# First chunk's attention: normalisation on GpSimd, the maximum ahead of the sums, four places for probabilities

**Profiler page.** How to read it: one execution, slowest core, us unless ns; L and a number is a source line. 1 busy time by engine, 2 the same in 40 slices (tenths; PEclk the granted TensorE clock), 3 DMA queues, 4 the chain that set the end, 5 groups by cost and what they waited for, 6 DMA issues and landing times.

```text
span 910.0 us, 14462 instructions
## 1 busy us (share of the span) xinstructions
PE 891.0 (98%) x5040; PEld 846.9 (93%) x5040; DVE 477.5 (52%) x1146; ACT 393.2 (43%) x978; POOL 83.9 (9%) x68
## 2 busy tenths in 40 slices
PE   6799999999999999999999999999999999999998
PEld 5799999999999999999999889998999999999997
DVE  6755555545555554555323555545545545545543
ACT  5566444433433343434345534434433434434433
POOL 2254300000000000000256400000000000000000
PEclk9999999999999999999999999999999999999999
DMA  8455322222221222220444300100200100100100
GB/s 279 136 168 177 113 77 64 64 84 63 63 71 64 76 63 73 60 67 0 142 116 139 116 1 0 69 0 0 69 0 0 69 0 0 69 0 0 36 1 36
DMA packets 36878, 59.72 MB, mean 66 GB/s; under 512 B 3952, under 2 KB 24816, under 8 KB 36848
## 3 DMA queue, kind: packets, MB, share of 16 engines
q1 hardware_dynamic: 36848, 59.33, 21.0%
HBM read 49.87 MB, written 9.44 MB: 65 GB/s over the span
## 4 chain that ended last, share of the span: by engine, by line
PE 94%; DVE 3%; ACT 1%; issue 1%; DMA 0%; SPq 0%; ACTq 0%; DVEq 0%
PE h_ps L305 43%; PE y_ps L330 22%; PE y_ps L337 21%; PE s_ps L265 3%; PE t_ps L292 3%; PE t_ps L280 1%; DVE probs L564 1%; DVE x_raw L577 1%; DMA qk_sb<-qk 0%; DVE probs L539 0%; DVE neg_max L546 0%; DVE row_sum L552 0%; ACT w_hi L400 0%; DVE act_in L598 0%; DVE probs L596 0%
## 5 line engine op out<-in xcount | busy, mean ns | idle before, releaser
L305 PE MATMUL h_ps<-x_hi,w_hi 128*128 128x384 f32 x768 | 264.0, 344 | 1.1 <-DVE g_raw L604 0.6
L305 PE MATMUL h_ps<-x_lo,w_hi 128*128 128x384 f32 x768 | 258.3, 336 | 0.0
L305 PE MATMUL h_ps<-x_hi,w_lo 128*128 128x384 f32 x768 | 257.6, 335 | 0.0
L305 PEld LDWEIGHTS h_ps<-x_hi,w_hi 128*128 128x128 f32 x768 | 144.7, 188 | 5.9 <-DVE g_raw L604 1.0
L305 PEld LDWEIGHTS h_ps<-x_hi,w_lo 128*128 128x128 f32 x768 | 144.5, 188 | 3.7
L305 PEld LDWEIGHTS h_ps<-x_lo,w_hi 128*128 128x128 f32 x768 | 144.2, 188 | 0.3 <-DVE x_lo L583 0.3
L610 DVE TENSOR_TENSOR g_lo<-g_raw,g_hi 128x384 fp32r<-128x384 f32 x192 | 107.2, 558 | 68.4 <-ACT g_hi L448 68.4
L448 ACT ACTIVATE g_hi<-g_raw 128x384 fp32r<-128x384 f32 x192 | 100.7, 524 | 93.9 <-DVE g_raw L604 56.1
L589 DVE TENSOR_TENSOR g_raw<-h_ps,act_in 128x384 f32<-128x384 f32 x96 | 53.5, 557 | 164.4 <-ACT act_in L430 164.4
L330 PE MATMUL y_ps<-g_hi,w_hi 128*128 128x384 f32 x384 | 134.1, 349 | 0.0
L430 ACT ACTIVATE act_in<-h_ps 128x384 f32<-128x384 f32 x96 | 47.1, 490 | 194.4 <-PE h_ps L305 194.4
(11 more groups left out here) (43 smaller groups left out, 961.0 us busy)
## 6 DMA issues: line engine op xcount, KB each, us to landing
qk_sb<-qk SPq DMA_DIRECT2D x72, 224.0 KB, 2.6
v_sb<-values SPq DMA_DIRECT2D x72, 128.0 KB, 2.1
w_raw<-w_in SPq DMA_DIRECT2D x32, 256.0 KB, 2.7
w_raw<-w_out SPq DMA_DIRECT2D x32, 256.0 KB, 2.9
layer_out<-y_out SPq DMA_DIRECT2D x6, 768.0 KB, 3.8
x_raw<-layer_out SPq DMA_DIRECT2D x6, 768.0 KB, 5.2
out<-y_out SPq DMA_DIRECT2D x5, 768.0 KB, 4.0
mask_sb<-mask SPq DMA_DIRECT2D x18, 128.0 KB, 2.1
```

The lines of the kernel that those rows point to most:

```text
L305: mm = pe.matmul(h_ps[j % 2][:, 0:CH], w[:, j, cols], x[:, kt, :], start=kt == 0 and a == 0, stop=kt == KT - 1 and a == 2)
```

**Old kernel.**

| | before |
|---|---|
| time, median of 3 runs | 911.75 us (911.4 to 912.96) |
| span of the profiled execution | 910.0 us |
| TensorE (PE) busy | 891.0 us, 98% |
| VectorE (DVE) busy | 477.5 us, 52% |
| ScalarE (ACT) busy | 393.2 us, 43% |
| GpSimd (POOL) busy | 83.9 us, 9% |

**Computes.**

```python
scores = (q @ k.transpose(0, 1, 3, 2)) / sqrt(64)
scores = where((rel >= 0) & (rel < 64), scores, -1e9)     # rel = query position - key position
attn = exp(scores - max(scores))
attn = attn / (sum(attn) + 1e-9)
x = (attn @ v)                                            # laid out as 2304 x 512
h = x @ moe_w_in;  x = maximum(0.01 * h, h) @ moe_w_out
h = x @ moe2_w_in; out = (h * cos(h)) @ moe2_w_out
```

**Modification.** GpSimd gets the first chunk's normalisation, in turn with its halves of weights: one half after each unit from unit 5 on, up to 8 halves, and the others afterwards. In VectorE's pipeline of the first chunk the maximum of a unit now comes directly after its masking, and the copy of an earlier unit's result comes before the sum and the reciprocal. The later chunks keep their order and their engines, and there are four places for probabilities in place of three.

```diff
-PRING = 3
+PRING = 4
...
         def _(pool):
-            for u in range(4 * FT):
+            def split_half(u):
                 t, half = u // 2, u % 2
                 hi = w_hi[:, t % FT, half * DM:half * DM + DM]
                 lo = w_lo[:, t % FT, half * DM:half * DM + DM]
                 pool.wait_ge(w_hi_done, u + 1)
                 pool.tensor_tensor(lo, w_raw[:, u % WSTAGES, :], hi.bitcast(F32), ALU.subtract).then_inc(w_ready, 1)
+
+            def normalise_first(p):
+                r = p % PRING
+                pool.wait_ge(inv_done, p + 1)
+                rows = probs[:, r, :].rearrange("p (a k) -> p a k", a=2)
+                inverse = bass.AP(tensor=row_inv, offset=2 * r, ap=[[2 * PRING, P], [1, 2], [0, P]])
+                pool.tensor_tensor(rows, rows, inverse, ALU.mult).then_inc(probs_done, 1)
+
+            for p in range(UNITS + 1):
+                if p < UNITS:
+                    normalise_first(p)
+                if 5 <= p < 5 + 2 * EARLY:
+                    split_half(p - 5)
+            for u in range(2 * EARLY, 4 * FT):
+                split_half(u)
...
             for p in range(UNITS + 5):
-                now, before = p < UNITS, 1 <= p <= UNITS
-                if now:
+                if p < UNITS:
                     scale_mask(0, p, first_banks)
-                if before:
-                    add_eps(0, p - 1)
-                if now:
                     row_max(0, p)
-                if before:
-                    invert(0, p - 1)
                 if 4 <= p < UNITS + 4:
                     copy_o(0, p - 4, first_banks)
-                if before:
-                    normalise(0, p - 1)
+                if 1 <= p <= UNITS:
+                    add_eps(0, p - 1)
+                    invert(0, p - 1)
                 if p >= 7 and (p - 7) % QT == 0:
                     split_x_block(0, (p - 7) // QT)
```

**After the run.** The kernel needs nearly the same time, 0.21% less.

| | before | changed |
|---|---|---|
| time, median of 20 runs each | 911.98 us (911.22 to 914.08) | 910.23 us (909.29 to 911.78) |
| ratio, with 95% interval | | 0.9979 (0.9972 to 0.9985) |
| span of the profiled execution | 910.0 us | 908.8 us |
| TensorE's first work on the last block of x | 36.10 us | 35.01 us |
| first chunk of layer 1 stored | 119.78 us | 118.67 us |

The kernel is faster by 0.21% by the ratio, and by 1.75 us between the medians. TensorE's restart is its first work on the last block of x. In the two traces the difference of 1.2 us is nearly all there by then: 1.09 us at the restart, 1.11 us at the first store, 1.2 us at the end of the span.

The account below looks back on a forecast made before the run. The prediction took VectorE, busy 11.62 of 12 us, to set the pace in the first chunk's attention, with transfers close behind. It summed 911.75 - 0.5 - 2.0 + 0.4 = 909.6 us, range 907.6 to 911.6.

Parts of the forecast that it names:

- faster by over 0.2%: Whole kernel: time falls by more than 0.2%, chance 0.54; within 0.2% had 0.39.
- The slower outcome that was feared: First chunk: subtractions hold up every sum and low part for 1.28 us; 913.8 us; slower by over 0.2%: 0.07.
- The cause of the gain: First chunk's attention: moving the normalisation to GpSimd takes 0.64 us a unit on average off VectorE.
- That the gain would pass whole to the end: After the first chunk's attention TensorE works without a gap, so the gain goes almost whole to the end.
- Unit 3's wait: VectorE at unit 3: no longer waits 0.70 us for a place, of which 0.5 us was counted.
- Four units at 0.5 us each: Units ahead of GpSimd's subtractions: four save about 0.5 us each, 2.0 us together.
- Later units lose 0.4 us: Units beside GpSimd's subtractions: VectorE's sums wait, four units lose 0.1 us each, 0.4 us.
- its cycle of 2.3 us: From unit 5: GpSimd's normalisation and subtraction, 1.92 us, plus hand-overs and two small operations, no better than 2.21 us.
- The tail at 0: Behind the last unit: two subtractions may delay VectorE's low part, the last normalisation no longer queues there; counted 0.

**Why the prediction was right in its range, with its largest term wrong.**

The prediction was 909.6 us (907.6 to 911.6), a gain of 2.15 us; 910.23 us was measured, a gain of 1.75 us, ratio 0.9979 (0.9972 to 0.9985). The direction and the cause of the gain were right. That the time came so close is in part luck: the terms, 2.1 us in sum (2.15 by the rounded forecast), came to 1.09 us in the traces, the largest of them was five times too large (2.0 us for 0.41), and errors of two others went the opposite way. The chance of 0.54 for "faster by over 0.2%" came true by a hair, with an interval that reaches from 0.15% to 0.28%. The slower outcome that was feared, each sum and low part of x held up for a full 1.28 us, happened nearly in full for one sum (1.30 us) and one low part (1.68) only.

Two words for what follows: a unit is one of the twelve parts of the first chunk's attention, counted from the masking of its scores on VectorE to the masking of the next, and an operation is held up when it runs beside a GpSimd subtraction and ends only about when that does. A free unit is one in which nothing was held up.

**The cause of the gain: the normalisation's move to GpSimd, as predicted.** The change's other two parts alone, with the normalisation left on VectorE, gave 912.1 us and a ratio of 0.9995 (0.9987 to 1.0004), no gain. Moving it to GpSimd as well, in turn with the subtractions, is all that separates this kernel from the changed one, at 0.9979 (0.9972 to 0.9985). The move without the other two parts was not run. VectorE's busy time from 12 to 24 us fell from 11.62 to 10.48 us, and TensorE started on the last block of x at 35.01 us, not 36.10.

**That the gain would pass whole to the end: right.** 1.09 us at that restart are 1.11 us at the first store of layer 1 and 1.2 us in the span. In the traces of all 14 kernels the stretch from the restart to the end took 873.6 to 874.0 us.

**Unit 3's wait, counted at 0.5 us: 0.34.** It was masked at 9.80 us, not 10.14. One pair of traces does not settle a term of this size: among all kernels with four places unit 3 was masked between 9.32 and 10.19 us. Four places in the kernel before gave a ratio of 0.9995 (0.9986 to 1.0004); three places in the changed kernel brought the wait back, 1.19 us long, and 0.9985 (0.9976 to 0.9994).

**Four units at 0.5 us each, 2.0 us: 0.41.** This term was over by 1.6 us. Unit 3 to unit 7 took 7.61 us before and 7.20 after. The prediction took 0.64 us off an average of 2.21; but both figures hold hold-ups, and a free unit of the kernel before took 1.93 us, of which the normalisation was 0.46. Without it 1.47 us would be left, and a free unit took 1.81. The 0.34 us between them is the new order, which the prediction left unpriced: three starts a unit come about 0.1 us later each. Two are of operations that need the one ahead (the maximum behind the masking, the reciprocal behind the sum); the third is the next masking behind the reciprocal, which does not need it, and why it starts late is not shown. With the old interleaving put back a unit took 1.47 us and the four took 6.63, 0.57 us less. The rest of the miss is not the order. From unit 3 to 4, with no copy yet, it was 1.33 us before and 1.28 after; from unit 4 to 5 it grew from 2.03 to 2.30, since VectorE waited 0.40 us for TensorE's values before its first copy; and the step from unit 5 to 6 fell from 2.31 to 1.81, most of it because its normalisation, held up by a subtraction to 0.81 us, had left VectorE.

**Later units lose 0.4 us: they gained 0.19.** Unit 7 to 11 took 10.09 us before, 9.90 after. The hold-up itself was as told: the two-column sums beside subtractions took 0.28 to 0.51 us, one near the end 1.30, in place of 0.17. What failed is the comparison: the prediction set its cycle of 2.3 us for these units against the average of all units, 2.21, and these units alone had taken 2.52 each before, with two low parts of x among them and hold-ups of their own, on normalisations (0.80 and 0.83 us) and on a sum ahead of the maximum (0.87). They took 2.48 after. And it missed where the subtractions' delay goes: TensorE stood 1.52 us for the fourth half of weights with unit 11's scores behind it, and loads of q and k queued behind loads of weights that waited for a subtraction.

**The tail at 0: 0.15 us won.** The last normalisation, which a subtraction had held up to 1.39 us, no longer queues on VectorE, but a sum of 1.30 and a low part of x of 1.68 us, in place of 0.17 and 0.56, take it back. Putting off the last two subtractions shortened this stretch by 0.58 us, the reduction by 0.94.

**What was given back.** With the subtractions cut to 16 of 512 columns the stage was 2.4 us shorter from unit 5 on, and the time 908.0 us, ratio 0.9952 (0.9936 to 0.9967), clear of the changed kernel's. So the subtractions still take more from this stage than the change earned in it (1.09 us). With epsilon left out it was 908.26 us, ratio 0.9952 (0.9937 to 0.9968). With epsilon added by a reduction, which the subtractions don't hold up, it was 908.95 us, ratio 0.9964 (0.9951 to 0.9978), an interval that overlaps the changed kernel's.

That VectorE's operations are held up by kind is a rule of the Trainium skill, in SBUF — State Buffer, section Who interferes with whom: an operation that takes one tensor from SBUF through both of VectorE's read ports (as the addition of a constant can), or two tensors from SBUF, contends with a GpSimd instruction that reads SBUF, and whichever was issued first keeps the shared port pair for its whole length; a reduction never contends on this chip. The runs agree with it: additions of up to 1.30 us and low parts of x of up to 1.68 us beside subtractions of 1.27 us, a two-column reduction at 0.16 and, though the section does not name the operation, a reciprocal at 0.17. It works in both directions: GpSimd's normalisation took 0.85 us, not 0.61, where VectorE's low part of x had started 0.17 us ahead of it. That the first one wins fits an exception too: in the kernel before, a sum that began within 0.02 us of a subtraction took 0.16 us and was not held.

**The rest of the timed gain.** The traces show 1.2 us and the times 1.75. A time is 1.8 us longer than its span, so the two profiled executions took about 911.8 and 910.6 us, where the medians are 911.98 and 910.23. The one lies below its median and the other above, by about 0.6 us together, and that is the difference. What makes the executions of one kernel differ by this much was not tried. TensorE's clock is a candidate: of 52 runs of the kernel before whose clock was kept, 36 had a mean of 0.9975 or less, of the changed kernel's 20 only one.

**What to carry to other kernels.**

When work moves to an idle engine, ask what that engine's own work then waits for, and who waits for it: here a delayed subtraction held TensorE's next scores and, through the order of one queue, other transfers. Price an operation from units in which nothing was held up, not from an average, and price a new order as well: here a maximum directly behind its masking and a reciprocal directly behind its sum each started about 0.1 us later than with another operation between them. Beside a busy GpSimd, choose VectorE operations that it does not hold up; the reduction in place of an addition of a constant took 0.94 us off the last stretch of its trace.

**What had not been expected of the hardware.**

TensorE's granted clock fell within this stage in some executions: to 0.50 (1.2 GHz in place of 2.4), for up to some 7 us, between 21 and 30 us. TensorE does short matrix products there with waits between them. The windows of the kernel with four places and the new order, which had it, from 22 to 28 us:

```profile
22.00:28.00 6.00, 5.66 (x25) 5.37 (x25) 5.53 (x20) 4.53 (x17) 3.31 (x3) 0.51 0.43 136
```

In the kernel before, profiled at a clock of 1.00 there, TensorE was busy for 3.83 us of these 6, with 27 products. What made the clock fall is not shown: in the kernel with four places alone it fell from 22 us on, and from 12 to 22 us TensorE had been busy for 7.17 of 10 us; in the kernel before, where it did not fall, for 7.36.

What it costs depends on what waits for TensorE. Runs of the kernel before with a mean clock of 0.9975 or less were longer than those with 0.9985 or more by 1.46 us on one chip (means of 17 and 3 runs, 912.68 and 911.22 us), by 1.22 on a second (8 runs against a single one), and by 0.10 on the third (11 and 2 runs, 911.89 and 911.79). So it is not certain that the clock is what lengthens them. But single executions of one kernel differ by as much as the change itself won: before comparing one pair of traces in a stage like this one, compare the clock of the stretch, and where each trace lies among the times of its kernel.
